# Moving one GpSimd wait and two residual splits in a fused attention and mixer kernel

### Which function is being tuned?

```python
xt = x.transpose(0, 2, 1)
h = np.maximum(xt @ w_tok1, 0.0) @ w_tok2       # w_tok1 768x256, w_tok2 256x768
u = x + h.transpose(0, 2, 1)
h2 = np.maximum(u @ w_ch1, 0.0) @ w_ch2         # w_ch1 512x1536, w_ch2 1536x512
return (u + h2).astype(np.float32)
```

### Which lines change?

GpSimd's first two fillings of the `w2` buffers wait for 8 and for 16 token steps; the first waited for the second product of round 0, the second is as it was (16 token steps). On ScalarE and VectorE, the work on `h1` of batch 1 moves one place or more back among the work on the blocks of `u`.

```diff
@@ gpsimd, over the rounds q
-                if q == 0:
-                    pool.wait_ge(prod_done, P6)
-                elif q == 1:
-                    pool.wait_ge(tok2_done, NGR * KT)
+                if q < 2:
+                    pool.wait_ge(tok2_done, 2 * KT * (q + 1))
                 wait_second(pool, q - 2)
                 split_w2(q)
@@ scalar, before round 0
             act.wait_ge(u_done, 2 * KT)
             high_u(0, 3)
             high_u(0, 4)
+            high_u(0, 5)
             high_h1(2)
-            high_u(0, 5)
             high_u(0, 6)
+            high_u(0, 2)
             high_h1(3)
-            high_u(0, 2)
@@ vector, before round 0
             for i in (4, 5, 6):
                 combine_u(0, i)
             low_u(0, 3)
-            low_h1(2)
             low_u(0, 4)
             low_u(0, 5)
-            low_h1(3)
+            low_h1(2)
             low_u(0, 6)
             low_u(0, 2)
+            low_h1(3)
```

### Where does the old version spend its time?

One profiled execution on the slowest core, in us unless ns is written; L12 is line 12 of the kernel. 1 busy time (PEld: TensorE's weight loads), 2 busy tenths in 40 slices (PEclk: granted clock), 3 DMA queues, 4 the chain that ended last, 5 costly groups with the idle time before them and its releaser, 6 DMA issues.

```text
span 491.2 us, 8248 instructions
## 1 busy us (share of the span) xinstructions
PE 466.2 (95%) x2896; PEld 419.0 (85%) x2896; DVE 293.9 (60%) x672; ACT 225.5 (46%) x475; POOL 139.5 (28%) x147
## 2 busy tenths in 40 slices
PE   4798779999999999999999999999999999999996
PEld 4676668788999999999998999899899889989985
DVE  5688787379676655556545775667636246354511
ACT  3898888565442334323231442445545335244411
POOL 6454455160255336643326445000000000000000
PEclk9999999999999999999999999999999999999999
DMA  9999998401121212122103224220010010001001
GB/s 204 187 208 204 208 213 147 133 1 43 44 86 44 87 43 87 43 87 71 58 3 127 87 86 159 86 100 0 1 64 0 0 43 21 0 0 64 0 0 64
DMA packets 53465, 38.11 MB, mean 78 GB/s; under 512 B 21440, under 2 KB 45760, under 8 KB 53440
## 3 DMA queue, kind: packets, MB, share of 16 engines
q1 hardware_dynamic: 53440, 37.78, 30.8%
HBM read 33.43 MB, written 3.15 MB: 74 GB/s over the span
## 4 chain that ended last, share of the span: by engine, by line
PE 79%; DMA 5%; SPq 4%; issue 4%; POOL 3%; ACT 2%; DVE 2%; POOLq 0%; DVEq 0%; ACTq 0%
PE bank L1214 19%; PE bank L1216 19%; PE bank L1215 19%; PE bank L1347 13%; PE bank L1348 7%; DMA kn<-in_k_dram 3%; SPq L367 2%; SPq L376 1%; DMA stg<-in_moe_w_tok_dram 1%; DMA v<-in_v_dram 1%; POOL xL L536 1%; PE bank L1266 1%; ACT e_sb L618 1%; PE bank L1244 1%; PE bank L1284 1%
## 5 line engine op out<-in xcount | busy, mean ns | idle before, releaser
L1214 PE MATMUL bank<-ucH,w1H 128*128 128x384 f32 x168 | 56.8, 338 | 0.8 <-DVE c L1060 0.6
L1216 PE MATMUL bank<-ucH,w1L 128*128 128x384 f32 x168 | 56.5, 336 | 0.0
L1215 PE MATMUL bank<-ucL,w1H 128*128 128x384 f32 x168 | 56.4, 336 | 0.0
L742 ACT ACTIVATE rH<-c 128x384 fp32r<-128x384 f32 x36 | 18.9, 526 | 69.5 <-DVE c L1060 69.5
L1216 PE MATMUL bank<-xkH,WkL 128*128 128x384 f32 x128 | 43.1, 336 | 0.0
L1214 PE MATMUL bank<-xkH,WkH 128*128 128x384 f32 x128 | 43.0, 336 | 0.0
L1215 PE MATMUL bank<-xkL,WkH 128*128 128x384 f32 x128 | 42.9, 335 | 0.0
L1216 PE MATMUL bank<-WvH,k2L 128*128 128x512 f32 x96 | 37.8, 394 | 0.0
L570 POOL TENSOR_TENSOR w2L<-stg,w2H 128x512 fp32r<-128x512 f32 x24 | 37.5, 1583 | 1.0
L1215 PE MATMUL bank<-WvL,k2H 128*128 128x512 f32 x96 | 37.8, 394 | 0.0
L1136 DVE SCALAR_TENSOR_TENSOR k<-bank,kr 128x384 f32<-128x384 f32 x32 | 17.8, 555 | 33.4 <-ACT kr L792 33.4
(11 more groups left out here) (141 smaller groups left out, 1190.1 us busy)
## 6 DMA issues: line engine op xcount, KB each, us to landing
stg<-in_moe_w_ch_dram SPq DMA_DIRECT2D x24, 512.0 KB, 3.5
vw<-in_v_dram SPq DMA_DIRECT2D x16, 240.0 KB, 4.7
kn<-in_k_dram SPq DMA_DIRECT2D x16, 192.0 KB, 3.9
qn<-in_q_dram SPq DMA_DIRECT2D x16, 192.0 KB, 4.1
v<-in_v_dram SPq DMA_DIRECT2D x16, 192.0 KB, 4.6
out_dram<-o_sb SPq DMA_DIRECT2D x12, 256.0 KB, 2.0
stg<-in_moe_w_k_dram SPq DMA_DIRECT2D x4, 512.0 KB, 3.5
stg<-in_moe_w_v_dram SPq DMA_DIRECT2D x4, 512.0 KB, 4.1
```

Of the source, the lines that this page charges most:

```text
L742: act.activation(rH[slot][:, f, half * GR:half * GR + GR], src, ACT.Relu).then_inc(rh_done, 1)
L1214: pe.matmul(dst, wH, mH, start=start, stop=False, **more)
L1215: pe.matmul(dst, wH, mL, start=False, stop=False, **more)
L1216: return pe.matmul(dst, wL, mH, start=False, stop=stop, **more)
```

### How fast was the old version?

| | before |
|---|---|
| median of 3 runs | 493.17 us (490.36 to 493.33) |
| profiled execution, time | 493.33 us |
| profiled execution, span of the trace | 491.2 us |
| TensorE matmul (PE) busy | 466.2 us, 95% |
| VectorE (DVE) busy | 293.9 us, 60% |
| ScalarE (ACT) busy | 225.5 us, 46% |
| GpSimd (POOL) busy | 139.5 us, 28% |
| granted TensorE clock | 1.00 of full speed |

### What was expected?

The prediction took TensorE to bound the kernel where the change acts. It added 1.1 us (order) and 1.2 us (filling), 2.3 in all, to a median of 493.2, making 495.4; it predicted 495.0 us, range 491.0 to 497.0.

### Did it help?

Run time went up by 0.91%.

| | before | changed |
|---|---|---|
| median of 11 runs, same series | 490.68 us | 495.43 us (494.04 to 498.41) |
| ratio of the times, 95% interval | | 1.0091 [1.0073, 1.0109], that is +4.5 us (the two medians are 4.75 us apart) |
| profiled execution, time / span | 493.33 / 491.2 us | 496.88 / 494.8 us |
| TensorE matmul busy | 466.2 us | 470.8 us |
| VectorE, ScalarE, GpSimd busy | 293.9, 225.5, 139.5 us | 294.4, 225.3, 140.3 us |

The account below looks back on a forecast made before the run.

Parts of the forecast that it names:

- reaches low_h1(3) about 1.1 us later: VectorE, new order: uses up 0.66 us idle, does two residuals of u (1.8 us) first; token(8) starts about 1.1 us later.
- ScalarE doesn't suffer: ScalarE sat idle for 2.02 us before high_h1(3), so it has the time for high_u(2).
- The earlier filling of w2 buys nothing: GpSimd: the filling's reader is round 1, well after the 124.34 us at which the filling began before the change.
- I take 1.2 us more on the same chain: VectorE's combine_u beside the w2 filling: two to three operations hit, 0.7 us each at most, delaying low_h1(3) by 1.2 us.
- TensorE, busy from there on, gives nothing back: TensorE after the late start of token(8): none of the 2.3 us delay is recovered.
- The filling taken out of 124 to 128 us relieves round 0: Round 0, with VectorE releasing later products sooner: saves 0.3 to 0.7 us of small waits, giving about 492.5 us.

### Why was the prediction right, and where its sum was short?

The sum of the forecast was 2.3 us more; the kernel is slower by 4.5 us (ratio 1.0091, and 1.0059 in a second series), in the traces all of it in round 0 of the channel mixer. The main cause: TensorE waits for the last residual of h1, low_h1(3) on VectorE, so that token(8), the first token step of batch 1, starts 3.51 us after its transposes instead of 0.51, and then TensorE runs about 3 us at half clock. In the traces round 0 takes 4.46 us more (20.69 against 16.23), 3.0 of it this wait and 1.5 the clock. When 16 matmuls with no use were put into that wait, the wait's 3.0 us remained and the clock's 1.5 went away: round 0 then took 2.98 us more, and the whole kernel measured 1.0046 [1.0023, 1.0070].

That 495.43 us came so close to the forecast of 495.0 is in good part luck. The forecast added to a median of 493.17 us of three runs; the eleven runs beside the changed kernel had 490.68. A base 2.5 us too high and a sum 2.4 us too low (2.3 against the 4.75 between the medians) cancelled. The direction and the chain (VectorE's last residual of h1 holds up TensorE) were right, the size was half of what came.

- **In the new order VectorE "reaches low_h1(3) about 1.1 us later": right.** With the order changed alone, round 0 took 1.01 us more in the trace, and the kernel measured 1.0009 [0.9992, 1.0027]. VectorE lost 0.66 us of idle time and did two residuals of u (1.73 us) first.
- **"ScalarE doesn't suffer": right.** In the changed kernel it does its last high part of u at 119.73 and that of h1 at 120.47; VectorE comes to the latter only at 123.46.
- **"The earlier filling of w2 buys nothing": right.** In the kernel before, the filling was done at 128.00 us and TensorE first read it at 140.13. From the end of round 0 to the end of the kernel both traces take nearly the same, 354.66 and 354.49 us.
- **"I take 1.2 us more on the same chain" for the filling of w2 beside combine_u (sums of blocks of u on VectorE): mis-sized.** This is the first of the two terms that were short. The forecast took 0.7 us at most for one disturbed operation; here three were disturbed by 0.4, 0.5 and 1.1 us, 2.0 together. With GpSimd's wait changed alone, the same 1.47 and 2.05 us operations appeared and round 0 took 1.27 us more (whole kernel 1.0016 [1.0000, 1.0033]), because VectorE's idle 0.66 us took up part. That slack can be used once only: the parts alone cost 1.27 and 1.01 us, 2.28 together, while both at once delay token(8) by 3.00. The prediction had charged the idle time to the order already, so the filling had to be entered with its full 2.0.
- **"TensorE, busy from there on, gives nothing back": true, but it was priced at full clock.** This is the term that was missing. After 3.0 us without work the granted clock fell to half (1.2 GHz of 2.4), matmuls of 384 columns started 0.32 instead of 0.17 to 0.18 us apart, and one token step with its product took 3.95 instead of 2.47 us. After waits of 1.0 us (order changed alone), 1.3 us (GpSimd's wait changed alone) and 1.6 us (8 useless matmuls put into the wait) in the same place it did not fall.
- **"The filling taken out of 124 to 128 us relieves round 0", the forecast's strongest way to the other side: did not happen.** VectorE waited for TensorE there, not for GpSimd: with the wait changed alone, nothing behind the start of token(8) became shorter (round 0 took 17.50 us, which is 16.23 plus the 1.26 us that token(8) waited longer).

The Trainium skill, "SBUF — State Buffer", section "SBUF: two separate sides", says that GpSimd and a VectorE operation with two SBUF inputs take a shared pair of ports in turn, each for the whole instruction. The traces agree. A combine_u, which reads two tensors from SBUF, took 2.05 instead of 0.95 us and ended 0.8 us after GpSimd's subtraction did (117.73 against 116.91), while the addition at 113.71, one of whose inputs is a PSUM bank, kept its 0.54 us beside the same GpSimd work. GpSimd pays too: its pair of subtractions took 3.86 us instead of 2.54.

The Trainium skill, "TensorE: Matmul & The Clock Gate", section "Part 1: The HAM clock gate", says that the clock has two levels and falls to the lower one when the engine lacks work. The traces agree on the levels, 1.00 and 0.50 of full speed. That the lack of work is the cause here fits as well: with 16 and with 8 useless matmuls in the wait the clock stayed at 1.00, in one trace each, and without them it fell, in two of two.

What stays open: the fall is not certain. In the second series of the changed kernel 3 of 12 executions had a mean clock of 1.000, and so had 7 of 23 of the kernel before beside it. Only one execution of each series was traced, so how often the fall comes in round 0, rather than in the attention stage, where the clock also falls in some executions, was not counted. So the 1.5 us of the clock are shown by traces and not by times: in the second series the changed kernel and the one with 8 useless matmuls measured 1.0059 [1.0031, 1.0086] and 1.0047 [1.0023, 1.0071]. The 1.0059 is 2.9 us [1.5, 4.2], less than the 4.51 us of its trace, and the reason stays open. That the parts alone come out at 0.8 and 0.4 us in the times and at 1.27 and 1.01 us in the traces is within their intervals and was not followed further.

### What carries over to other kernels?

When TensorE is bound by nothing but one short wait, look at what stands ahead of its releaser in that engine's queue, and let that engine do first what TensorE needs first, even if its input comes late. Work moved earlier "because its buffer is free" isn't free if its reader is far away: here it slowed, by 2.0 us, a VectorE chain that had 0.66 us of slack. Add delays on one chain before taking off the chain's slack, once; and price a wait of TensorE of 3 us with the half clock that may follow it, here half as much again.

### What did the runs show of the hardware that was not expected?

The clock fell after a wait of 3.0 us of the changed kernel, in one trace as the work began again (124.2) and in another 1.5 us after it had begun (about 125.6), and came back about 3 us later. In the attention stage it once fell after a gap of only 1.7 us in the changed kernel (0.50 from 73 to 76 us, TensorE idle from 69.8 to 71.5), and in its second trace from 20 to 23 us, when the longest gap between 10 and 20 us had been 1.0 us; it did not fall after gaps of 2.1 and 2.4 us in the kernel before. So the length of one gap alone doesn't decide it. And adding 16 useless matmuls to a wait of TensorE, in a kernel that TensorE bounds, shortened round 0 by 1.5 us in the trace (19.21 against 20.69).
